# A three-part kernel (retention, routed experts, slot experts) on one core: weight loads reordered in the attention loop, fewer filling matmuls, one extra gather, and the slot logits turned by TensorE and summed by VectorE

**Profile.** How to read it: one execution, slowest core, us unless ns; L and a number is a source line. 1 busy time by engine, 2 the same in 40 slices (tenths; PEclk the granted TensorE clock), 3 DMA queues, 4 the chain that set the end, 5 groups by cost and what they waited for, 6 DMA issues and landing times.

```text
span 456.2 us, 10998 instructions
## 1 busy us (share of the span) xinstructions
PE 431.0 (94%) x4530; PEld 337.4 (74%) x4530; DVE 219.7 (48%) x440; ACT 155.3 (34%) x309; POOL 139.1 (30%) x144
## 2 busy tenths in 40 slices
PE   4979999999999999999999999999999999999970
PEld 4868888886586877887797798788779776744540
DVE  4656867677741543463544443444444623432132
ACT  2122221216233444444454443444434432211131
POOL 1442523220430536325333333343260150320000
PEclk9999999999799999999999999999999999999997
DMA  8999999998589488295495493691831976999998
GB/s 273 413 417 421 421 420 421 421 366 309 182 289 339 150 268 322 79 364 197 132 358 190 150 373 119 216 367 55 293 113 48 345 259 203 383 383 426 419 357 270
DMA packets 33394, 131.50 MB, mean 288 GB/s; under 512 B 5621, under 2 KB 12430, under 8 KB 26446
## 3 DMA queue, kind: packets, MB, share of 16 engines
q1 hardware_dynamic: 24558, 116.48, 66.9%
q0 software_dynamic: 5200, 7.95, 6.4%
q10 hardware_dynamic: 3600, 6.56, 3.8%
HBM read 117.66 MB, written 13.30 MB: 287 GB/s over the span
## 4 chain that ended last, share of the span: by engine, by line
PE 89%; DMA 5%; DVE 2%; issue 1%; SPq 0%; ACT 0%; POOL 0%; POOLq 0%; DVEq 0%
PE bank L1442 12%; PE bank L1444 11%; PE bank L1443 11%; PE gbank L1325 6%; PE ybank L1375 5%; PE bank L1348 4%; DMA out<-orow 4%; PE ybank L1553 3%; PE ybank L1534 3%; PE gbank L1509 3%; PE ybank L1509 3%; PE bank L1704 3%; PE ybank L1393 3%; PE ybank L1368 3%; PE ybank L1489 3%; PE ybank L1358 2%
## 5 line engine op out<-in xcount | busy, mean ns | idle before, releaser
L1442 PE MATMUL bank<-xT_hi,w_hi 128*128 128x432 f32 x256 | 97.5, 381 | 0.0
L1444 PE MATMUL bank<-xT_hi,w_lo 128*128 128x432 f32 x256 | 92.0, 359 | 0.0
L1443 PE MATMUL bank<-xT_lo,w_hi 128*128 128x432 f32 x256 | 91.9, 359 | 0.0
L761 ACT ACTIVATE hT<-bank 128x432 f32<-128x432 f32 x64 | 33.9, 530 | 109.3 <-PE bank L1444 103.8
L922 DVE TENSOR_TENSOR w_lo<-w_raw,w_hi 128x1024 fp32r<-128x1024 f32 x30 | 36.6, 1222 | 50.9 <-ACT w_hi L721 41.9
L654 POOL DMA_INDIRECT slot_logits<-lcur,logit_row_of_row x32 | 34.3, 1071 | 85.4 <-DVE lcur L1109 78.0
L1442 PEld LDWEIGHTS bank<-xT_hi,w_hi 128*128 128x128 f32 x256 | 48.1, 188 | 12.4 <-issue 9.2
L641 POOL DMA_INDIRECT xg<-x_rows,token_of_row x32 | 33.7, 1054 | 68.7 <-PE ybank L1459 40.7
L1444 PEld LDWEIGHTS bank<-xT_hi,w_lo 128*128 128x128 f32 x256 | 48.1, 188 | 2.4
L1443 PEld LDWEIGHTS bank<-xT_lo,w_hi 128*128 128x128 f32 x256 | 48.5, 189 | 1.8
L647 POOL DMA_INDIRECT gate_of_row<-gate_scales,token_of_row x32 | 33.0, 1031 | 43.4 <-DMA gate_scales<-gT 18.9
(11 more groups left out here) (215 smaller groups left out, 648.2 us busy)
## 6 DMA issues: line engine op xcount, KB each, us to landing
qkv<-in_qkv SPq DMA_DIRECT2D x21, 1024.0 KB, 13.7
w_raw<-in_w SPq DMA_DIRECT2D x32, 512.0 KB, 4.8
w<-in_w SPq DMA_DIRECT2D x8, 2048.0 KB
units<-in_v SPq DMA_DIRECT2D x12, 1024.0 KB, 16.1
units<-in_w2t SPq DMA_DIRECT2D x20, 512.0 KB, 8.6
units<-in_v SPq DMA_DIRECT2D x5, 2048.0 KB, 16.1
x_rows<-xrow ACTq DMA_DIRECT2D x25, 256.0 KB, 7.2
units<-in_w2t SPq DMA_DIRECT2D x3, 2048.0 KB, 16.1
```

What stands on the lines that cost most here:

```text
L761: act.activation(hT[:, m, :], bank[OUT[m % 2]][:, 0:TC], ACT.Relu).then_inc(s_hT, 1)
L1442: pe.matmul(out, wh, xh, start=first_, stop=False)
L1443: pe.matmul(out, wh, xl, start=False, stop=False)
L1444: return pe.matmul(out, wl, xh, start=False, stop=last_)
```

**Old kernel.**

| what | value |
|---|---|
| median of 3 runs | 458.81 us (456.2, 458.81, 459.19) |
| the profiled execution | 458.1 us |
| its span, first to last instruction | 456.2 us |
| mean granted clock of TensorE | 0.986 |
| PE / PEld busy | 431.0 / 337.4 us |
| DVE / ACT / POOL busy | 219.7 / 155.3 / 139.1 us |
| moved by DMA | 131.50 MB, mean 288 GB/s |

**Reference program.**

```python
# 1. retention, batch 4, heads 8, 768 steps, head size 64
for t in range(S):
    state = gamma * state + outer(k[t], v[t])
    y[t] = q[t] @ state / sqrt(D)
x = y as [3072 tokens, 512]
# 2. one expert of 8 for each token, by the largest logit
logits = x @ w_gate
e = argmax(logits); gate = softmax(logits)[e] * sigmoid((x @ w_output_gate)[e])
x = gate * (relu(x @ w1[e]) @ w2[e])
# 3. 32 slots, 4 for each of 8 slot experts
logits = x @ phi                                   # [3072, 32]
slot_in = softmax(logits, over tokens).T @ x       # [32, 512]
slot_out = relu(slot_in[e] @ v1[e]) @ v2[e]
out = softmax(logits, over slots) @ slot_out       # [3072, 512]
```

**Patch.**

1. SP: w1 pieces 2 and 3 are loaded in the third turn of the loads, w2t pieces 0 to 7 two by two in the turns from the fourth on, and w1 pieces 0 and 1 behind the loop. ACT and POOL make the parts of pieces 2 and 3 in rounds 2 and 3 of the loop; ACT and DVE those of pieces 0 and 1 after it. PE's waits follow.
2. PE: 3 identity matmuls in place of 6 at L1379, and 2 in place of 4 at L1416.
3. POOL: sidx is set to zero at the start, and before the first gathers, once DVE has done "Tj", a gather of x rows by sidx writes part 3 of xg, which nobody reads; the real gather of that part waits for it.
4. `logits`: PE turns lraw by the identity; DVE sums the four groups with one reduction into a new tile lsum, then scales each part from there, each sum read four times over.

```diff
@@ SP @@
             for r_ in range(T // 3 - 1):
                 load(3 * r_ + 3)
-                if r_ < 2:
-                    load_w1(0, r_)
+                if r_ == 2:
+                    load_w1(0, 2)
+                elif r_ > 2:
+                    load_wT_piece(2 * r_ - 6)
                 load(3 * r_ + 4)
-                if r_ > 0:
-                    load_wT_piece(r_ - 1 if r_ <= NP else 2 * r_ - NP - 1)
+                if r_ == 2:
+                    load_w1(0, 3)
+                elif r_ > 2:
+                    load_wT_piece(2 * r_ - 5)
                 load(3 * r_ + 5)
-                if NP <= r_ < T // 3 - 2:
-                    load_wT_piece(2 * r_ - NP)
...
-            load_w1(0, 2)
-            load_w1(0, 3)
+            load_w1(0, 0)
+            load_w1(0, 1)
@@ POOL @@
+            pool.memset(sidx[:, :], 0)
...
-                        with pool.If(bt < 2):
-                            pool.wait_ge(s_hi1, bt + 1)
-                            at = bass.ds(bt * PIECE, PIECE)
-                            pool.tensor_tensor(w1_lo[:, at], w1_raw[:, at], w1_hi[:, at].bitcast(F32), ALU.subtract).then_inc(s_lo_first, 1)
+                        for p in range(2, NP):
+                            with pool.If(bt == p):
+                                pool.wait_ge(s_hi1, p - 1)
+                                pool.tensor_tensor(piece_of(w1_lo, p), piece_of(w1_raw, p), piece_of(w1_hi, p).bitcast(F32), ALU.subtract).then_inc(s_lo_first, 1)
...
+            pool.wait_ge(s_r, routed("Tj"))
+            pool.sem_inc(s_alone_pool, 1)
+            pool.indirect_dma_start(xg[0:SUB, NS - 1, :], None, x_d, bass.IndirectOffsetOnAxis(ap=sidx[0:SUB, 0:1], axis=0)).then_inc(s_woken, 16)
             pool.wait_ge(s_r, routed("idx"))
             for s in range(NS):
+                if s == NS - 1:
+                    pool.wait_ge(s_woken, 16)
                 gather_x(0, s)
@@ ACT @@
-                        for p in range(2):
+                        for p in range(2, NP):
                             with act.If(bt == p):
                                 w1_high(0, p)
...
-            w1_high(0, 2)
+            w1_high(0, 0)
...
-            w1_high(0, 3)
+            w1_high(0, 1)
@@ DVE @@
-            w1_low(0, 2)
-            w1_low(0, 3)
+            for p in range(2):
+                dve.wait_ge(s_hi1, 3 + p)
+                dve.tensor_tensor(piece_of(w1_lo, p), piece_of(w1_raw, p), piece_of(w1_hi, p).bitcast(F32), ALU.subtract).then_inc(s_lo1, 1)
...
+                dve.tensor_reduce(lsum[0:SUB, :, :], bank[7][0:SUB, :].rearrange("p (n g s) -> p n s g", g=4, s=SLOTS), X, ALU.add).then_inc(s_ls, 1)
+                dve.wait_ge(s_ls, i + 1)
                 for s in range(NS):
-                    dve.tensor_scalar(lcur[0:SUB, s, :], bank[7][0:SUB, s * P:(s + 1) * P], gx[0:SUB, s:s + 1], pad[0:SUB, cols(i, s)],
-                                      ALU.mult, ALU.add).then_inc(s_lc, 1)
+                    dve.tensor_scalar(lcur[0:SUB, s, :].rearrange("p (g s) -> p g s", s=SLOTS), bc(lsum[0:SUB, s:s + 1, :], [SUB, 4, SLOTS]),
+                                      gx[0:SUB, s:s + 1], pad[0:SUB, cols(i, s)], ALU.mult, ALU.add).then_inc(s_lc, 1)
@@ PE @@
-            for _ in range(6):
+            for _ in range(3):
                 pe.matmul(bank[0][:, 0:P], turn[:, 0, 0:P], turn[:, 0, 0:P], start=True, stop=True)
...
-            for _ in range(4):
+            for _ in range(2):
                 pe.matmul(bank[1][:, 0:P], ident, ident, start=True, stop=True)
...
-                    mm = pe.matmul(bank[7][0:SUB, s * P:(s + 1) * P], lraw[:, s * SUB:(s + 1) * SUB], slotsum, start=True, stop=True)
+                    mm = pe.transpose(bank[7][0:SUB, s * P:(s + 1) * P], lraw[:, s * SUB:(s + 1) * SUB], ident)
```

**Effect.** The kernel now needs 0.7% less time.

The kernel after takes 454.7 us, the median of 9 runs (453.89 to 456.9); the kernel before, run beside it on the same chip, takes 458.69 us (9 runs, 456.2 to 459.39). The ratio is 0.993, with a 95% interval of 0.9904 to 0.9956: 2.0 to 4.4 us less. The forecast of 458.0 us had 0.8 us less. The time lies in the range given, but the gain is some four to five times the likeliest one (3.2 us by the ratio, 4.0 by the medians). It sits where the prediction had put nothing: in the rounds of h tiles.

What follows compares the result with a forecast made beforehand. The prediction took PE, busy 94% of the span, as the bound. Its terms for the four parts, 0 - 0.8 - 0.1 + 0.1 = -0.8 us on the median of 458.8, gave 458.0 us, range 453.9 to 461.0.

Steps and rivals of the forecast that it cites:

- The bound: Whole kernel: PE is busy 94% of the span, so a change counts where it shortens PE's order or waits.
- Part 1 at 0: Attention loop's first round: moving weight pieces out leaves both stalls, 0 us, bounds -3.6 to +2.5.
- the most that the first edit can bring back: Attention loop's first round: its tiles 1 to 5 lose 3.6 us against the second round's, the ceiling for moving weight pieces.
- the first rival: Attention loop's first round: less DMA backlog removes both stalls, -3.6 us, giving 454.4 us; chance 0.22.
- The fetches wait longer: Attention loop's first round: each instruction fetch waits up to 1.25 us more, up to +2.5 us, 460.5 us; chance 0.18.
- Part 2 at -0.8: Routing behind the attention loop: fewer identity matmuls let PE load products sooner, -0.8 us, bounds -0.45 to -0.95.
- Part 3 at -0.1: Gathers of x after idx: an early extra gather brings little, -0.1 us, bounds -0.7 to +1.0.
- Part 4: Logits: transposes cost PE the same as matmuls, VectorE's extra work is hidden except in the last chunk; +0.1 us (0 to +1.9).
- the h rounds of 32 us unchanged: Rounds of h tiles: a sign that the forecast is right, each round still taking 32 us.
- the logits 0.47 us longer: VectorE's logits, each chunk: forecast 0.5 us longer (0.3 to 0.8), hidden behind h tiles in the rounds.
- The tail's +0.1: Last chunk of logits: 0.5 us goes onto PE, nearly all taken by its 0.54 us wait for weights; +0.1 us.
- The clock in the tail: Tail: with transposes alone for some 3.4 us PE falls to 1.2 GHz, +2.8 us, 460.8 us; chance 0.06.

Runs made afterwards that it cites:

- padded kernel: Kernel before with a wait and sixteen small matmuls added on PE ahead of the attention loop; one execution, 459.47 us.
- e7_held: Kernel after with the loads of tiles 3 to 8 held until three tiles ahead of use; 456.53 us, ratio 0.9942 to the kernel before.
- e10_held_later: e7_held with three of the eight w2t pieces loaded behind the last q, k and v; 455.51 us, ratio 0.9923 to the kernel before.
- e2_part1: Kernel before with only the weight pieces' edit (moved out of the first round); 457.98 us, ratio 0.9995.
- e8_part3: Kernel before with the early gather alone; 458.36 us, ratio 1.0.
- e12_six_and_four: Kernel after with six and four identity matmuls, as before, in place of three and two; 454.94 us, ratio 0.9933 to the kernel before.
- e1_part4: Kernel before with only the logits' edit (transposes, one reduction, scalings from its result); 455.31 us, ratio 0.9937.
- e3_parts23: Kernel before with three and two identity matmuls and the early gather, without the other edits; 456.77 us, ratio 0.9975.
- e11_after_again: Kernel after unchanged, run once more with its own profile; 454.47 us, ratio 0.9915 to the kernel before.
- e5_sum_only: Kernel before with only VectorE's half of the logits' edit: PE's product stays, the sum is taken twice; 458.96 us, ratio 1.0001.
- e4_turn_only: Kernel before with only PE's half of the logits' edit: transposes for products, group sum left out; 455.32 us, ratio 0.9929.

**Why the prediction was right, and where it was wrong.**

**The bound: right.** PE is busy 95%, and the edit that shortened PE's order in every round is the one that counted. The edit of DMA order and the early gather did not count.

**Part 1 at 0: right, with its reason.** The stalls stay while the DMA engines are full. That they are waits for PE's instructions was a reading, and is now shown by the padded kernel. The sentence that the 3.6 us are "the most that the first edit can bring back" was too generous, and the first rival stands on it. With the stalls nearly gone in e7_held the loop ends no sooner, and with both gone in e10_held_later 0.9 us sooner, since it is bound by its transfers too. That rival named 454.4 us, and the measurement is 454.7. It agrees by chance: its mechanism didn't occur, the stalls are in the trace of after. "The fetches wait longer" didn't occur either: the stalls of the trace of after are 1.05 and 1.65 us, against 1.21 and 1.65, and e2_part1 leaves at most 0.7 us of loss where the rival had 2.5.

**Part 2 at -0.8: right up to idx, and behind it where the clock is the same.** The chain up to idx is 0.8 us shorter, and at equal length of the half-clock stretch x is turned 0.9 us sooner. In the first trace of the kernel after nothing was left of it. The prediction costed the w2 products of that stretch as if its length were fixed, and it is anything from 3.4 to 10.2 us in these traces.

**Part 3 at -0.1: right.** GpSimd's first real gather comes 0.24 us sooner behind idx, PE isn't waiting for it, and e8_part3 has a ratio of 1.0 (0.9975 to 1.0025).

**Part 4: the term that failed.** "On PE four matmuls become four transposes of the same size: 272 ns a pass for either: 0." The durations were right, and they were durations of one pass. The count stood in the same row: x64 for L1498, where eight chunks of four calls make 32. The identity matmuls say it too, x12 for six calls. A float32 product with slotsum is two passes of PE, a float32 transpose is one. Taking that in would have given four passes less a chunk. Such a pass costs 0.11 us of PE's time (0.43 over four), its weight load included, and not the 272 ns of its record, since the records overlap. Seven rounds of 0.43 are 3.0 us. With the prediction's other terms that makes -0.8 - 3.0 = -3.8, so 455.0 us, and 454.7 was measured. Of the signs that the prediction named, "the h rounds of 32 us unchanged" is the one that failed: they went from 32.08 to 31.65 us. The time fell into the range only because the range was wide enough for the rivals; none of them had this mechanism.

The rest of part 4 held: the logits 0.47 us longer (0.5 said), a scaling 343 ns (340 said), hidden in the rounds. The tail's +0.1 was 0 by the two terms shown above, the second of which the prediction lacked for the same reason.

**The clock in the tail: false.** In the kernel after PE has transposes alone from 385.27 to 388.72 us, then fillers. The window over most of them, with the granted clock behind the busy times:

```profile
386.00:391.00 5.00, 5.00 (x41) 4.43 (x42) 3.45 (x10) 2.05 (x5) 2.01 (x2) 1.00 0.98 379
```

It is the upper level all through, as from 384 to 386, and up to 403 us nothing changes in that.

**What to carry to other kernels.**

Before a PE instruction is priced, divide the count of its row by the calls that the code makes. The mean of a row is that of one record, and a float32 product can be two where a transpose of the same tiles is one. Then ask what a pass adds to the order, by the distance between starts and not by the record's length. And when a stall sits in a stretch whose DMA share is 1.0, removing it may only move the wait: first look at what the transfers do with the time.

**What the runs showed that I had not expected.**

- A float32 matmul of 128x108 by 128x128 is two records and two weight loads, a transpose of that size one of each. The weight load alone has a mean of 172 ns in the first case and 130 ns in the second.
- TensorE's lower level can also come after a stall of the first round. In e12_six_and_four the window 31 to 37 has a mean granted clock of 0.72, behind the stall of 1.65 us, and tile 5 took 7.16 us, against 5.53 in the kernel after. In e1_part4 and e3_parts23 it came behind a first stall of 1.88 us, and the same 123 matmuls to the next stall took 6.6 us in place of 5.0 (mean clock 0.74); that next stall was then only 0.2 to 0.3 us. In the other traces it didn't come, not even in e11_after_again behind 1.95 us. How much of the spread of one kernel's runs over 3 to 5 us is due to such stretches was not measured.
- GpSimd's scatter of the logits has a mean of 1.44 us where VectorE scales from SBUF, and 1.07 us where it scales from PSUM (e5_sum_only against e4_turn_only; what the scatter does is the same). It is off the path, and its cause was not tried.
